# P times V with V stationary in 64-column tiles, and the top-k mask split between VectorE and GpSimd

### What is the reference?

```python
# attention: batch 4, heads 8, seq 576, head_dim 64
scores = scale * np.matmul(q, k.transpose(0, 1, 3, 2))
kth = np.partition(scores, -32, axis=-1)[..., -32:-31]
scores = np.where(scores >= kth, scores, -1e9)
attn = np.exp(scores - scores.max(-1, keepdims=True))
attn = attn / (attn.sum(-1, keepdims=True) + 1e-09)
x = np.matmul(attn, v)              # to (2304, 512): tokens x (heads * head_dim)
x = (x @ w_a) * (x @ w_b) @ w_out   # 512 -> 1536 -> 512, the MLP
# then a mixture of 8 experts with one expert per token: 512 -> 1024 -> 512
```

### What does the change do?

1. P times V: V is the stationary operand, one head (64 columns) at a time, into output rows 0 to 63 or 64 to 127; transposed P streams. Both heads of a turn (two tiles, or the mixed one) come out together, already transposed. The transposes of the output and the columns of ones go.
2. The row sums come from the exponential's own accumulation; VectorE takes the reciprocals, and a product of the reciprocals (broadcast over 64 columns) with the identity spreads them over the output's layout. ScalarE copies product and spread out together, and GpSimd multiplies them into xT.
3. Mask: VectorE writes 1e30 where a score lies below the 32nd largest, GpSimd subtracts that from the scores, and the exponential comes after it.
4. The subtraction that makes x_lo moves from VectorE to GpSimd.

```diff
 # VectorE, after the last MAX8 of a tile
+    dve.tensor_scalar(under[:, u, :], score[:, r, 0:S], top[:, r, TOP_K - 1:TOP_K], FAR_BELOW,
+                      ALU.is_lt, ALU.mult).then_inc(under_done, 1)
 # GpSimd
-    pool.drain()
-    pool.tensor_scalar(keep[:, s % 2, :], score[:, s % RING, 0:S],
-                       top[:, s % RING, TOP_K - 1:TOP_K], None, ALU.is_ge).then_inc(kept, 1)
-    pool.tensor_tensor(score[:, s % RING, 0:S], score[:, s % RING, 0:S], keep[:, s % 2, :],
-                       ALU.mult).then_inc(masked, 1)
+    pool.tensor_tensor(score[:, m % RING, 0:S], score[:, m % RING, 0:S], under[:, m % 2, :],
+                       ALU.subtract).then_inc(masked, 1)
...
+    pool.tensor_tensor(xT[:, ds(at, cols)], ox[:, slot, 0:cols], ox[:, slot, P:P + cols],
+                       ALU.mult).then_inc(x_copied, 1)
...
+    pool.tensor_tensor(x_lo[:, :, :], xTk[:, :, ds(((g - 2) & 3) * CH, CH)],
+                       x_hi[:, :, :].bitcast(F32), ALU.subtract).then_inc(x_low, 1)
 # VectorE, once a turn instead of two of each
+    dve.tensor_scalar(rec[:, slot, 0:heads], den[:, slot, 0:heads], 1e-9, None, ALU.add)
+    dve.reciprocal(rec[:, slot, 0:heads], rec[:, slot, 0:heads])
 # ScalarE: the copies of oraw, the two scalings and the copy to xT go
+    act.copy(ox[:, slot, :], oB[:, at:at + 2 * P]).then_inc(o_copied, 1)
     act.activation(score[:, m % RING, 0:S], score[:, m % RING, 0:S], ACT.Exp,
-                   bias=negm[:, m % RING:m % RING + 1], scale=SCALE).then_inc(exp_done, 1)
+                   bias=negm[:, m % RING:m % RING + 1], scale=SCALE,
+                   accum_out=den[:, slot, a:a + 1]).then_inc(exp_done, 1)
 # TensorE, P times V
-    for i in range(KT):
-        ins = pe.matmul(oB[:, cols], pT[:, m % 2, i * P:(i + 1) * P],
-                        vsb[:, jj, i, cols], start=i == 0, stop=i == KT - 1)
+    for i in range(KT):
+        for a in range(2):
+            d = slice(a * D, (a + 1) * D)
+            if mixed:
+                c = i * P + a * REST
+                at = pT[:, m % 2, c:c + REST]
+            else:
+                at = pT[:, (m - 1 + a) % 2, i * P:(i + 1) * P]
+            ins = pe.matmul(oB[d, out_at:out_at + (REST if mixed else P)], vsb[:, jj, i, d], at,
+                            start=i == 0, stop=i == KT - 1)
 # TensorE, one or two slots later
+    pe.wait_ge(rec_ready, turn)
+    for a in range(2):
+        cols = slice(a * REST, (a + 1) * REST) if mixed else slice(0, P)
+        of = rec[:, slot, 0 if mixed else a:1 if mixed else a + 1]
+        ins = pe.matmul(oB[a * D:(a + 1) * D, at:at + (REST if mixed else P)],
+                        of.broadcast_to([P, D]), ident[:, cols], start=True, stop=True)
...
-    pe.transpose(oB[:, 256:256 + P], src, ident[:, :]).then_inc(x_turned, 1)
```

More of the change, by code:

```diff
@@ L173, in program @@
         negm = sb1("negm", [P, RING])
[L174 to L177, removed]
+        den = sb1("den", [P, 2, 2])
+        rec = sb1("rec", [P, 2, 2])
+        ox = sb1("ox", [P, 2, 2 * P])
         xT = sb1("xT", [P, KD * 2 * S])
@@ L336, in turn_no, with spread_at, last_of @@
         def turn_no(half, m):
-            return half * 2 * NX + m // TILES * NX + LAST.index(m % TILES) + 1
+            return half * 2 * NX + m // TILES * NX + m % TILES // 2 + 1
+        def spread_at(g, s, att, carry):
+            for lag in (LAG_V + 1, LAG_V + 2):
+                got = last_of(stage(g, s, lag, att, carry))
+                if got:
+                    soon = got[1] % TILES == TILES - 2 or got[1] == SLOTS - 1
+                    if soon == (lag == LAG_V + 1):
+                        return got
+            return None
+        def last_of(got):
+            return got if got and got[1] % TILES in LAST else None
         def mlp_units(s, ab, y):
@@ L394, in load_v @@
             def load_v(pair, j):
[L395 to L398, removed]
+                if not (isinstance(pair, int) and pair < 2):
+                    sp.wait_ge(pv_done, (pair - 1) * NX)
                 for a in range(2):
-                    c = a * (D + 1)
+                    c = a * D
                     sp.dma_start(vsb[:, j, 0:MAIN, c:c + D],
@@ L519, in _, with mask, scale_x @@
                 lower_qk(0, 0, t)
-            def keep_scores(s, n):
-                pool.wait_ge(top_ready, n + 1)
-                pool.sem_inc(mask_begun, 1)
-                pool.drain()
-                pool.tensor_scalar(keep[:, s % 2, :], score[:, s % RING, 0:S],
-                                   top[:, s % RING, TOP_K - 1:TOP_K], None, ALU.is_ge).then_inc(kept, 1)
-            def mask(s, n):
-                pool.wait_ge(exp_done, n + 1)
-                pool.tensor_tensor(score[:, s % RING, 0:S], score[:, s % RING, 0:S], keep[:, s % 2, :],
-                                   ALU.mult).then_inc(masked, 1)
+            def mask(got):
+                if not got:
+                    return
+                _, m, n = got
+                pool.wait_ge(under_done, n + 1)
+                pool.tensor_tensor(score[:, m % RING, 0:S], score[:, m % RING, 0:S], under[:, m % 2, :],
+                                   ALU.subtract).then_inc(masked, 1)
+            def scale_x(got):
+                if not got:
+                    return
+                hf, m, _ = got
+                turn = turn_no(hf, m)
+                cols = REST if m % TILES == TILES - 1 else P
+                at = ((hf & 1) * 2 + m // TILES) * (2 * S) + ((hf >> 1) & 1) * S + m % TILES // 2 * P
+                slot = (turn_no(0, m) - 1) % 2
+                pool.wait_ge(o_copied, turn)
+                pool.tensor_tensor(xT[:, ds(at, cols)], ox[:, slot, 0:cols], ox[:, slot, P:P + cols],
+                                   ALU.mult).then_inc(x_copied, 1)
             def hidden(g, s):
@@ L544, in half @@
             def half(g, att, carry, more, ab, y):
[L545 to L572, removed]
@@ new lines, in half @@
+                for s in range(SLOTS):
+                    mask(stage(g, s, LAG_EXP, att, carry))
+                    w = (g * SLOTS + s - FIRST_SPLIT) if isinstance(g, int) and g < 2 else -1
+                    if 0 <= w < PIECES:
+                        pool.wait_ge(w_high, w + 1)
+                        at = w % 4 * PIECE
+                        pool.tensor_tensor(w_lo[:, w // (4 * KD), w // 4 % KD, at:at + PIECE],
+                                           stage_w[:, w % STAGES * PIECE:(w % STAGES + 1) * PIECE],
+                                           w_hi[:, w // (4 * KD), w // 4 % KD, at:at + PIECE].bitcast(F32),
+                                           ALU.subtract).then_inc(w_low, 1)
+                    j, t = s // TILES, turning_at(s)
+                    if att and (more or j == 0) and t is not None:
+                        lower_qk(2 * g + j + 1, 1 - j, t)
+                    scale_x(spread_at(g, s, att, carry))
+                    if ab:
+                        hidden(g, s)
+                    if s == LAG_X - 1 and ab:
+                        pool.wait_ge(x_high, g - 2 + 1)
+                        pool.tensor_tensor(x_lo[:, :, :], xTk[:, :, ds(((g - 2) & 3) * CH, CH)],
+                                           x_hi[:, :, :].bitcast(F32), ALU.subtract).then_inc(x_low, 1)
@@ L658, in _ @@
-            dve.memset(vsb[:, :, :, 2 * D + 1:2 * D + 2], 1.0).then_inc(dve_set, 1)
             def sums(got):
-                if not got or got[1] % TILES not in LAST:
+                if not last_of(got):
                     return
                 hf, m, n = got
[L665 to L676, removed]
@@ L678, in search @@
-            def search(m, n, i):
+                turn, slot = turn_no(hf, m), (turn_no(0, m) - 1) % 2
+                heads = 1 if m % TILES == TILES - 1 else 2
+                dve.wait_ge(exp_done, n + 1)
+                if not (isinstance(hf, int) and turn_no(hf, m) <= 2):
+                    dve.wait_ge(rec_spread, turn - 2)
+                dve.tensor_scalar(rec[:, slot, 0:heads], den[:, slot, 0:heads], 1e-9, None, ALU.add
+                                  ).then_inc(rec_steps, 1)
+                dve.wait_ge(rec_steps, turn)
@@ L680, in search @@
+                dve.reciprocal(rec[:, slot, 0:heads], rec[:, slot, 0:heads]).then_inc(rec_ready, 1)
+            def search(g, m, i):
                 r, u = m % RING, m % 2
+                n = g * SLOTS + m
                 steps = (search_steps_a, search_steps_b)[u]
-                base = (n - u) // 2 * 6 if isinstance(n, int) else n * 3 - 3 * u
+                base = (g * (SLOTS // 2) + m // 2) * (2 * (TOP_K // 8) - 1)
                 src = score[:, r, 0:S] if i == 0 else work[:, u, :]
@@ L706, in take @@
                                           ).then_inc(max_ready, 1)
-                    dve.match_replace(work[:, u, :], best8, src, GONE).then_inc(steps, 1)
+                    if 8 * (i + 1) == TOP_K:
+                        if not (isinstance(n, int) and n < 2):
```

(117 more changed lines are left out.)

44 lines of the change are left out of this document (19 added, 25 removed).

### What does the profiler show before the change?

The page is one execution under the profiler, slowest core; times in us unless marked ns, Lnnn a source line. Parts: engine busy times, 40 slices in busy tenths (PEclk is TensorE's granted clock), DMA queues, the critical chain, the costliest instruction groups (busy, mean ns, idle before and its releaser), DMA issues.

```text
span 1423.6 us, 26412 instructions
## 1 busy us (share of the span) xinstructions
PE 1291.2 (91%) x8176; PEld 1170.9 (82%) x8176; DVE 895.6 (63%) x2031; ACT 674.5 (47%) x1520; POOL 843.0 (59%) x672
## 2 busy tenths in 40 slices
PE   4877768999999999999999999899966999999898
PEld 3766767998998998998999899797955877777786
DVE  5999999887878877878879887000146044444400
ACT  3666656556555564665656655221211333333333
POOL 3888887776666666656667666120315476667633
PEclk9788779999999999999999999999986999999999
DMA  3112202012111202201301200206052344433200
GB/s 94 40 43 62 66 19 65 16 40 51 54 34 54 73 21 66 69 21 52 83 26 41 76 13 29 67 18 202 22 179 84 115 157 152 150 138 127 81 17 10
DMA packets 132560, 97.01 MB, mean 68 GB/s; under 512 B 61821, under 2 KB 115069, under 8 KB 132416
## 3 DMA queue, kind: packets, MB, share of 16 engines
q1 hardware_dynamic: 125728, 79.20, 18.5%
q0 software_dynamic: 4000, 11.28, 2.2%
q10 hardware_dynamic: 2688, 4.72, 1.1%
HBM read 85.74 MB, written 11.27 MB: 68 GB/s over the span
## 4 chain that ended last, share of the span: by engine, by line
PE 63%; issue 12%; POOL 11%; POOLq 6%; DVE 3%; ACT 3%; DMA 0%; SPq 0%; ACTq 0%; DVEq 0%
PE mB L1080 19%; PE mB L1092 12%; PE oB L1143 7%; PE sB L1124 5%; PE tB L1163 4%; POOL keep L526 4%; PE mB L1216 4%; PE sB L1216 3%; POOLq L525 3%; PE sB L1221 3%; POOLq L510 2%; PE mB L1221 2%; POOL score L532 2%; POOL xg L595 2%; POOL out_dram L601 1%
## 5 line engine op out<-in xcount | busy, mean ns | idle before, releaser
L532 POOL TENSOR_TENSOR score<-score,keep 128x576 f32<-128x576 f32 x144 | 185.2, 1286 | 218.1 <-ACT score L933 217.6
L696 DVE MAX8 top<-work 128x8 f32<-128x576 f32 x432 | 304.8, 747 | 1.0 <-issue 0.9
L526 POOL TENSOR_SCALAR keep<-score,top 128x576 bf16<-128x576 f32 x144 | 253.0, 1757 | 37.8 <-issue 26.7
L1080 PE MATMUL mB<-x_hi,w_hi 128*128 128x288 f32 x768 | 233.3, 304 | 9.1 <-DVE x_lo L717 9.1
L1080 PE MATMUL mB<-x_lo,w_hi 128*128 128x288 f32 x768 | 227.2, 296 | 0.0
L1080 PE MATMUL mB<-x_hi,w_lo 128*128 128x288 f32 x768 | 226.7, 295 | 0.0
L707 DVE MATCH_REPLACE8 work<-top,work 128x576 f32<-128x576 f32 x288 | 211.7, 743 | 0.0
L1092 PE MATMUL mB<-hT,wo 128*128 128x288 f32 x768 | 197.5, 410 | 1.7 <-ACT b_sb L947 1.0
L1143 PEld LDWEIGHTS oB<-vsb,pT 128*128 128x128 f32 x1440 | 186.2, 202 | 11.0 <-issue 5.9
L1143 PE MATMUL oB<-vsb,pT 128*128 128x65 f32 (+1 forms) x1440 | 189.3, 281 | 5.1 <-ACT xT L927 3.5
L1092 PEld LDWEIGHTS mB<-hT,wo 128*128 128x128 f32 x768 | 143.0, 192 | 39.3 <-ACT b_sb L947 1.4
(11 more groups left out here) (146 smaller groups left out, 2493.7 us busy)
## 6 DMA issues: line engine op xcount, KB each, us to landing
e_raw<-in_moe_w_dram SPq DMA_DIRECT2D x16, 2048.0 KB, 12.3
wo<-in_moe_w_out_dram SPq DMA_DIRECT2D x32, 768.0 KB, 4.4
rows_dram<-yrow ACTq DMA_DIRECT2D x24, 192.0 KB, 2.1
qraw<-in_q_dram SPq DMA_DIRECT2D x32, 128.0 KB, 2.3
kraw<-in_k_dram SPq DMA_DIRECT2D x32, 128.0 KB, 2.5
vsb<-in_v_dram SPq DMA_DIRECT2D x32, 128.0 KB, 2.5
hT<-in_moe_w_a_dram SPq DMA_DIRECT2D x16, 192.0 KB, 2.6
hT<-in_moe_w_b_dram SPq DMA_DIRECT2D x16, 192.0 KB, 2.4
```

Of the source, the lines that this page charges most:

```text
L526: pool.tensor_scalar(keep[:, s % 2, :], score[:, s % RING, 0:S], top[:, s % RING, TOP_K - 1:TOP_K], None, ALU.is_ge).then_inc(kept, 1)
L532: pool.tensor_tensor(score[:, s % RING, 0:S], score[:, s % RING, 0:S], keep[:, s % 2, :], ALU.mult).then_inc(masked, 1)
L696: ins = dve.max(best8, src)
L1080: ins = pe.matmul(bank[:, 0:CH], ww[:, w, kk, at], x[:, kk, :], start=n == 0, stop=n == 3 * KD - 1)
```

### How fast was the old version?

| what | value |
|---|---|
| time, median of 3 (lowest to highest) | 1421.15 us (1416.80 to 1425.49) |
| the profiled execution, its span | 1425.38 us, 1423.6 us |
| TensorE matmul busy | 1291.2 us (91%) |
| VectorE busy | 895.6 us (63%) |
| GpSimd busy | 843.0 us (59%) |
| ScalarE busy | 674.5 us (47%) |
| chain that ended last, by engine | TensorE 63%, issue 12%, GpSimd 11% and its queue 6%, VectorE 3%, ScalarE 3% |

### Did it help?

New time over old: 1.0128, so slower.

| kernel | median | runs | ratio to the kernel before |
|---|---|---|---|
| before | 1422.95 us (1416.80 to 1425.49) | 4 | |
| after | 1437.39 us (1436.52 to 1440.04) | 4 | 1.0128, interval 1.0086 to 1.0170 |

By the ratio in the table the change made the kernel slower by 1.3%, about 18 us. That ratio is not the quotient of the two medians, which differ by 14 us or 1.0%; the two profiled executions differ by 11 us. The forecast was 1393 us, faster by 2%.

What follows compares the result with a forecast made beforehand. VectorE was the fullest engine in the first two halves, TensorE the bound from the third half to the attention's end. 1421 - 40 (P times V) + 9 (later x_lo) + 3 (VectorE, first two halves) gave about 1393 us, range 1364 to 1432.

Steps and rivals of the forecast that it cites:

- P times V in column halves: TensorE, P times V: two tiles cost about 1.07 us instead of 2.12, about 7 us saved a half, about 40 in six.
- the 2 us that were set aside for changing the array's form: TensorE, each half: 2 us added for changing the array's form, beside 2 for the spreads.
- The forecast's half of about 117 us: From the third half to the attention's end: a half of 18 slots, 6.4 us each, lasts about 117 us.
- the load of 128 stationary columns: TensorE, P times V before: this load sets the pace, 106 ns a record; 65 columns alone would need 55 ns.
- the pace of 128 streamed columns: TensorE, P times V after the change: 128 columns stream per record, 108 ns, over 64 stationary ones.
- GpSimd's shorter mask gives waits back, so 0 to 5 us: VectorE, first two halves: the comparison adds about 10 us a half, waits given back leave 0 to 5 us together.
- An addition that was counted as a saving: VectorE, reciprocals: the change takes about 0.2 us of work off, against a comparison of 0.4 to 0.7 us per tile.
- A later x_lo, 9 us: On the path once a half: x_lo takes about 2.6 us on GpSimd, not VectorE's 1.36; about 9 us in all.
- VectorE fits in the MLP halves: MLP halves: the comparison, 0.4 to 0.7 us per tile, fits into VectorE's 31 us idle of 160.
- The way to slower that was named: P times V: column halves run one after the other, 2.1 us a turn, kernel near 1450 us; slower overall got 0.22.

### Why was the prediction wrong?

The forecast was 1393 us, from 40 us saved on TensorE, 9 lost to a later x_lo and about 3 to VectorE's comparison in the first two halves. Measured were 1437.39 us, 1.28% above the kernel before by the ratio of the runs, 1.0% by the medians.

**The main cause.** The saving on TensorE was there, but two costs that were put at 12 us together came to about 50. (x_lo is the low part of the MLP's input, made once a half; its start marks the stage.) First, in the two halves before the MLP begins VectorE was busy all the time once its first scores had come, and the comparison went on top with nothing to hide it: the first x_lo came 21.4 us later (258.0 us against 236.6). Second, x_lo, moved to GpSimd, came later than was reckoned. TensorE waited for it 26.3 us instead of 9.1, and at six of the eight places it then ran for some microseconds at the 1.2 GHz level: the 48 products behind x_lo took 67.0 us over all eight, against 54.7. That is 29.5 us where 9 were forecast. With P times V's saving of about 43 us the three figures add up to 8 of the 11 us by which the profiled executions differ. With products that don't need x_lo put into that wait, and the addition ahead of the reciprocals made one element at a time, the kernel took 1388.90 us, 2.1% below before.

**P times V in column halves: right.** About 7 us a half were forecast, from 2.12 to 1.07 us per two tiles. It took 1.24 us, and the spread 0.22 a turn; with the mixed tile's 0.73 a half comes to 8 x 1.24 + 2 x 0.73 + 10 x 0.22 = 13.6 us, against the 20.7 that the forecast had for before: 7.1 us saved, about 43 in six halves. That the sum is met so closely is partly luck: the products took 11.4 us where 9.7 were forecast, and the 2 us that were set aside for changing the array's form show in no run as a term of their own (the 13.6 us hold whatever that cost inside the products). The forecast's half of about 117 us is 115 by its own slot of 6.4 us; no term hangs on it. Taking the heads in turn, so that neighbouring products share a column half, brought a record from 65 to 108 ns and the kernel to 1471.76 us. The estimate that the load of 128 stationary columns had set the pace before (106 ns a record though only 65 columns streamed) was not tested by a run; the pace of 128 streamed columns, put at 108 ns, is what the products took in turn. In the Trainium skill, the page "TensorE: Matmul & The Clock Gate", in "Part 3: Packing small matmuls — row/col tiling", says that small products set at different positions of the array run concurrently. The 65 ns against 108 ns agree.

**"GpSimd's shorter mask gives waits back, so 0 to 5 us": wrong.** This is the step that failed in the first two halves. It was read from 142.30 busy us of 160, as if the other 18 us were, at least in part, waits for GpSimd spread over the stage. The waits of VectorE before the change, 0 to 240 us (us in total, times, longest), show what they were:

```profile
DVE top L696 <- ACT score L876: 15.4, 2, 13.6
```

One wait of 13.6 us for the first scores, at the start. Behind it, from 30 to 230 us, the busy times by stretch of the kernel before (TensorE, its weight loads, VectorE, ScalarE, GpSimd) have VectorE at 198.94 of 200 us:

```profile
30.00:230.00 200.00, 145.20 (x853) 134.46 (x852) 198.94 (x513) 122.74 (x301) 168.45 (x148) 0.80 0.18 46
```

So a shorter mask on another engine had nothing to give back, and every instruction added to VectorE was time. The comparison's records until the first x_lo sum to 18.6 us. With the comparison left out that x_lo came at 234.7 us instead of 258.0.

**An addition that was counted as a saving.** One addition and one reciprocal per turn were to replace two of each. But the addition on two elements per row took 851 ns in the mean over the first 258 us, up to 1.24 us; each that took over 0.4 us ended 0.02 to 0.03 us behind a GpSimd instruction, mostly the mask's subtraction. On one element it takes 140 ns. With the addition split into two of one element each, the first x_lo came 10.8 us earlier and the kernel took 1418.58 us, level with before. In the Trainium skill, the page "SBUF — State Buffer", in "SBUF: two separate sides", says that VectorE and GpSimd share one pair of ports, that an instruction that needs it holds it to its end, and that the other engine blocks. The additions' ends right behind those of GpSimd's instructions agree.

**A later x_lo, 9 us: right in kind, mis-sized.** This is the second step that failed. The duration was right (2.61 us against 1.36), and so was the place on the path: eight times 1.25 us is 10. Two things were left out. Before, a product P times V (1.06 us) stood on TensorE while x_hi was made, and hid part of the way to x_lo; after the change no such product falls into that slot. TensorE's timeline at one place, before

```profile
580.97 1.22 PE L1143 MATMUL oB<-vsb,pT 128*128 128x65 f32 x10
...
583.75 0.40 PE L1080 MATMUL mB<-x_hi,w_hi 128*128 128x288 f32 x1 [0.68 <-DVE x_lo L717]
```

and after:

```profile
594.62 0.60 PE L1055 MATMUL mB<-x_hi,w_hi 128*128 128x288 f32 x1 [3.10 <-POOL x_lo L585]
```

So the wait grew from 0.68 to 3.10 us, not by 1.25. And the granted clock fell behind six of the eight waits (before, behind one): at this place 48 products took 9.21 us instead of 6.65, so a wait of 3.1 us cost 2.6 us more. With products of x_hi put ahead, the time from the first to the last x_lo fell from 734.1 to 711.8 us and the kernel to 1406.92 us. In the Trainium skill, "TensorE: Matmul & The Clock Gate", "What's actually happening", the low clock is called the default, and activity what lifts it. The 240 ns between starts behind the wait and the 133 ns later show the two levels; two of the eight waits, of 3.08 and 3.30 us, were followed by no fall.

**VectorE fits in the MLP halves: right in the main.** Busy 150.94 of 160 us, it looked like the next bound. Part of that is not work: from 320 to 800 us a comparison took 760 ns in the mean, against 508 in the first two halves, as some were held up beside GpSimd. With the comparison left out VectorE was at 128.34 us, and still the stretch from first to last x_lo took 732.8 us, against 734.1, so VectorE was not what held these halves. It still answered late, though: x_lo put back on VectorE kept TensorE waiting 26.4 us, as on GpSimd.

**The way to slower that was named** (the column halves one after the other, 1450 us) did not happen. The time came out near it for other reasons.

**What stays open.** By medians the split addition gained 19 us, of which the trace places 11. The waits of VectorE's comparison for GpSimd in the MLP halves (29.0 us after the change) went with the comparison when it was left out, and the stretch hardly moved; whether they cost something once the wait for x_lo is filled was not tried. Why the clock fell behind some of the waits and not behind others as long stays open too.

### What carries over to other kernels?

Idle time of an engine in a stretch counts only when it is known where it lies: one start-up wait can make a saturated engine look 11% free, as here, and then work moved to it is paid in full. When one engine gets faster, look for what its old work had been hiding (here the subtraction for x_lo) and give it something to do in that time, such as the products that don't need the late operand. An instruction of two elements isn't free: its price depends on what the neighbouring engine holds at that moment, so take it from a place with the same neighbours.

### What did the runs show of the hardware?

- A VectorE addition of a constant on 128x2 elements took up to 1.25 us, ending with the running GpSimd instruction; on 128x1 elements none took over 0.16 us. MAX8 and MATCH_REPLACE8, at 0.75 and 0.74 us, were not touched by GpSimd (none took over 0.77 us).
- A comparison of 128x576 elements on VectorE took 0.50 us, but 21 of the 104 after the first x_lo took 1.08 to 2.73 us, and each of these ended 0.31 to 0.32 us behind a GpSimd instruction, the mask's subtraction or x_lo.
- It works in the other direction too. With x_lo on VectorE, GpSimd's subtraction took 2.76 us instead of 1.29 while x_lo ran beside it. GpSimd's timeline in that kernel:

```profile
590.83 1.29 POOL L539 TENSOR_TENSOR score<-score,under 128x576 f32<-128x576 f32 x1
598.31 2.76 POOL L539 TENSOR_TENSOR score<-score,under 128x576 f32<-128x576 f32 x1 [6.20 <-DVE under L707]
```

- Two fp32 products in different column halves of TensorE ran side by side: 65 ns a record of 128 streamed columns, 108 ns in the same half.
- A wait of 3.1 us of TensorE was followed by about 6 us at the 1.2 GHz level, so it cost 5.7 us in all (3.1 and 2.6). A wait as long, of 3.08 us, that ended at 482 us was not: the products behind it started 133 ns apart.
- The accumulation of the exponential appears as an instruction of its own behind each exponential on ScalarE, 0.20 us long (203 ns in the mean over 77).
